# Second product of two chained MLP layers: passes outside, PSUM banks inside

## The edit

In both layers the loop over the three passes (hi x hi, hi x lo, lo x hi) goes outside, and the loop over the banks inside. Each bank still gets the same three matmuls in the same order, with the same start and stop flags; the waits for the bank of the tile before stand ahead of the first pass, and the signals that a bank is complete are given in the last pass.

```diff
--- before.py
+++ after.py
@@ -706,15 +706,15 @@
         def hidden_out(pe, T, f):
             n = FC * T + f
             pe.wait_ge(g_ready, n + 1)
-            for d in range(KC):
-                if f == 0 and T > 0:
-                    pe.wait_ge(y_free, KC * (T - 1) + d + 1)
-                wc = slice(DM + d * P, DM + d * P + P)
-                for i, (w, g) in enumerate(((w_hi, g_hi), (w_hi, g_lo), (w_lo, g_hi))):
+            for i, (w, g) in enumerate(((w_hi, g_hi), (w_hi, g_lo), (w_lo, g_hi))):
+                for d in range(KC):
+                    if f == 0 and T > 0 and i == 0:
+                        pe.wait_ge(y_free, KC * (T - 1) + d + 1)
+                    wc = slice(DM + d * P, DM + d * P + P)
                     last = nc.tensor.matmul(y_ps[d][:, 0:NT], w[:, f, wc], g[:, f % 2],
                                             start=(f == 0 and i == 0), stop=(f == FC - 1 and i == 2))
-                if f == FC - 1 and d < KC - 1:
-                    last.then_inc(y_ready, 1)
+                    if f == FC - 1 and i == 2 and d < KC - 1:
+                        last.then_inc(y_ready, 1)
             last.then_inc(g_free, 1)
 
         def output_copy(a, T):
@@ -1440,18 +1440,18 @@
 
             def hidden_out2(i, f):
                 pe.wait_ge(g2_ready, FC * i + f + 1)
-                for m in range(SUB2):
-                    if f == 0:
-                        if i:
-                            pe.wait_ge(y2_copied, SUB2 * (i - 1) + m + 1)
-                        else:
-                            pe.wait_ge(y_free, KC * (TILES - 1) + m + 1)
-                    gc = slice(m * P, m * P + P)
-                    for j, (g, w) in enumerate(((g2_hi, w_hi), (g2_hi, w_lo), (g2_lo, w_hi))):
+                for j, (g, w) in enumerate(((g2_hi, w_hi), (g2_hi, w_lo), (g2_lo, w_hi))):
+                    for m in range(SUB2):
+                        if f == 0 and j == 0:
+                            if i:
+                                pe.wait_ge(y2_copied, SUB2 * (i - 1) + m + 1)
+                            else:
+                                pe.wait_ge(y_free, KC * (TILES - 1) + m + 1)
+                        gc = slice(m * P, m * P + P)
                         last = nc.tensor.matmul(y_ps[m][:], g[:, f % 2, gc], w[:, f, DM:2 * DM],
                                                 start=(f == 0 and j == 0), stop=(f == FC - 1 and j == 2))
-                    if f == FC - 1 and m < SUB2 - 1:
-                        last.then_inc(y2_ready, 1)
+                        if f == FC - 1 and j == 2 and m < SUB2 - 1:
+                            last.then_inc(y2_ready, 1)
                 last.then_inc(g2_free, 1)
 
             keep_busy(pe, 6)
```

## What the kernel has to compute

```python
def _moe_ref(x, w_in, w_out):          # layer 1
    h = np.maximum(x @ w_in, 0.0)
    return (h * h @ w_out).astype(np.float32)

def _moe2_ref(x, w_in, w_out):         # layer 2
    h = x @ w_in
    g = np.maximum(h, 0.0) + np.log1p(np.exp(-np.abs(h)))
    return (g @ w_out).astype(np.float32)
```

## The kernel as it stood

| | |
|---|---|
| time, median of 3 | 905.18 us |
| the profiled execution | span 906.7 us; its own time is not listed apart, the three timed runs took 905.02, 905.18 and 906.31 us |
| PE busy (matmul) | 895.6 us, 99% of the span |
| PEld busy (weight load) | 837.6 us, 92% |
| DVE busy | 608.1 us, 67% |
| ACT busy | 440.2 us, 49% |
| POOL busy | 331.7 us, 37% |
| chain that ended last, PE's share | 94% |
| of it first product: layer 1 (L665), layer 2 (L1437) | 21%, 22% |
| of it second product: layer 1 (L714), layer 2 (L1451) | 21%, 22% |
| mean granted TensorE clock | 0.996 |

### Its profile

One profiled execution on the slowest core, in us unless ns is written; L12 is line 12 of the kernel. 1 busy time (PEld: TensorE's weight loads), 2 busy tenths in 40 slices (PEclk: granted clock), 3 DMA queues, 4 the chain that ended last, 5 costly groups with the idle time before them and its releaser, 6 DMA issues.

```text
span 906.7 us, 15100 instructions
## 1 busy us (share of the span) xinstructions
PE 895.6 (99%) x5875; PEld 837.6 (92%) x5875; DVE 608.1 (67%) x1058; ACT 440.2 (49%) x1073; POOL 331.7 (37%) x160
## 2 busy tenths in 40 slices
PE   9999899999999999999999999999999999999998
PEld 7888899999999999999999998999989999899897
DVE  4677767766765776645145977767767777677675
ACT  5557455644546445453466634434444434434433
POOL 8679978688585976856100000000000000000000
PEclk9999999999999999999999999999999999999999
DMA  9654142221414221100155400200200200200000
GB/s 313 220 192 146 44 163 85 73 83 67 151 71 137 84 71 42 45 27 1 57 153 168 117 1 1 70 1 1 70 1 0 71 1 1 70 1 1 36 1 35
DMA packets 22038, 65.15 MB, mean 72 GB/s; under 512 B 2272, under 2 KB 9440, under 8 KB 21968
## 3 DMA queue, kind: packets, MB, share of 16 engines
q1 hardware_dynamic: 21968, 64.20, 21.2%
HBM read 54.76 MB, written 9.44 MB: 71 GB/s over the span
## 4 chain that ended last, share of the span: by engine, by line
PE 94%; POOL 3%; DVE 1%; issue 1%; ACT 0%; DMA 0%; ACTq 0%; POOLq 0%; DVEq 0%
PE bank L1437 22%; PE bank L1451 22%; PE bank L665 21%; PE bank L714 21%; PE bank L290 2%; POOL prod L466 2%; PE bank L560 1%; POOL w_lo L743 1%; PE bank L608 1%; PE bank L487 1%; PE bank L633 1%; PE bank L299 0%; PE bank L377 0%; DMA qk_first<-in_qk_grp 0%; DVE w_lo L743 0%
## 5 line engine op out<-in xcount | busy, mean ns | idle before, releaser
L665 PE MATMUL bank<-x_hi,w_hi 128*128 128x288 f32 x508 | 155.1, 305 | 3.7 <-DVE g_lo L703 3.7
L466 POOL TENSOR_TENSOR prod<-sc,vt 128x1344 f32<-128x1344 f32 x42 | 134.8, 3236 | 59.1 <-DVE sc L454 50.5
L714 PE MATMUL bank<-g_hi,w_hi 128*128 128x288 f32 x512 | 151.5, 296 | 0.0
L714 PE MATMUL bank<-g_hi,w_lo 128*128 128x288 f32 x512 | 151.0, 295 | 0.0
L714 PE MATMUL bank<-g_lo,w_hi 128*128 128x288 f32 x512 | 150.9, 295 | 0.0
L703 DVE TENSOR_TENSOR g_lo<-bank,g_hi 128x288 fp32r<-128x288 f32 x128 | 58.1, 455 | 138.3 <-ACT g_hi L698 138.2
L665 PE MATMUL bank<-x_lo,w_hi 128*128 128x288 f32 x508 | 150.6, 297 | 0.0
L665 PE MATMUL bank<-x_hi,w_lo 128*128 128x288 f32 x508 | 150.5, 296 | 0.0
L1111 ACT ACTIVATE sp_abs<-bank 128x384 f32<-128x384 f32 x96 | 46.9, 489 | 194.4 <-PE bank L1437 194.3
L420 POOL TENSOR_TENSOR prod<-qt,kt 128x1344 f32<-128x1344 f32 x42 | 130.5, 3115 | 24.1 <-DVE sc L427 20.5
L1437 PE MATMUL bank<-x_lo,w_hi 128*128 128x384 f32 x384 | 129.9, 338 | 0.0
(11 more groups left out here) (110 smaller groups left out, 1632.9 us busy)
## 6 DMA issues: line engine op xcount, KB each, us to landing
w_raw<-in_w SPq DMA_DIRECT2D x32, 512.0 KB, 4.0
qk<-in_qk_grp SPq DMA_DIRECT2D x12, 576.0 KB, 4.8
kt<-in_k_loc SPq DMA_DIRECT2D x7, 960.0 KB, 4.8
vt<-in_v_loc SPq DMA_DIRECT2D x7, 960.0 KB, 4.8
vg<-in_v_grp SPq DMA_DIRECT2D x16, 320.0 KB, 3.5
x_scratch<-ys SPq DMA_DIRECT2D x32, 144.0 KB, 3.2
x_raw<-x_scratch SPq DMA_DIRECT2D x6, 768.0 KB, 4.6
out<-y SPq DMA_DIRECT2D x18, 256.0 KB, 2.0
```

The costliest lines, as they stand in the source:

```text
L466: nc.gpsimd.tensor_tensor(dst, pb, win, ALU.mult).then_inc(prod_ready[m % 2], 1)
L665: last = nc.tensor.matmul(h_ps[f % 2][:, 0:NT], w[:, f, wc], x[:, T % 2, kc], start=(kc == 0 and i == 0), stop=(kc == KC - 1 and i == 2))
L714: last = nc.tensor.matmul(y_ps[d][:, 0:NT], w[:, f, wc], g[:, f % 2], start=(f == 0 and i == 0), stop=(f == FC - 1 and i == 2))
```

## A guess before measuring

The prediction took TensorE to bound both layers (busy 99% of the span, 94% of the chain that ended last). Zero for the steady part, 2.7 + 0.5 = 3.2 us slower gave 908.3 us, range 904.6 to 910.5.

## Measured

| | before | after |
|---|---|---|
| time, median of 18 runs on each side | 905.1 us | 908.0 us |
| profiled execution: time, span | span 906.7 us | 907.74 us, 905.9 us |
| PE busy | 895.6 us | 894.5 us |
| mean granted TensorE clock | 0.996 | 0.996 |

The account below looks back on a forecast made before the run.

Parts of the forecast that it names:

- A matmul costs the same into either bank: Second products, both layers: start to start 0.23 us inside a bank and across a change of bank, so zero change.
- the steady part: The stream of matmuls away from the tile ends: no matmul or weight load taken away, counted as zero.
- The strongest way to the other side: Second products: alternating banks gain 5 ns on each of 2,400 matmuls, 12 us, giving 896 us; faster by over 0.2%: chance 0.10.
- The wait at the tile ends of layer 2: TensorE waits for a bank freed late, about 0.55 us at each of 5 tile ends, 2.7 us.
- ScalarE's delay: Layer 2's tile ends: copies start later and run back to back, next activation reached 0.5 to 0.7 us later.
- the slack: Layer 2's tile ends: 0.07 us from the bank freed at 574.69 to TensorE's weight load at 574.76.
- The end of the program: Layer 2's last tile: copies end about 0.5 us later, and with them the last store; +0.5 us.
- the sum: Whole kernel: 2.7 us at layer 2's tile ends plus 0.5 us at the last tile, 3.2 us slower.
- Layer 1 pays nothing: Layer 1's tile ends: copies of 288 columns, about 0.4 us each, their delay expected to fit in slack; no cost.

## Review

### Why the prediction was right

**The outcome.** The order cost 2.9 us (908.0 us after 905.1, ratio 1.003). In the traces 2.1 us of it lie at the ends of layer 2's tiles, where TensorE then waits, and 0.9 us behind the last matmul. The cause is that all banks of a tile now become complete at the end of its last chunk, so that ScalarE's copies out of PSUM begin 0.93 us later. With no matmul moved and only the two "bank complete" signals of a layer-2 tile given that late, the kernel took 908.91 us, the kernel before beside it 905.82; with the old order put back in the last chunk alone it took 905.75 beside 905.82.

**A matmul costs the same into either bank: right.** The prediction read 0.23 us from start to start inside a bank and across banks, and counted nothing for the steady part. Inside the new passes, where every matmul changes the bank, it is 0.23 us again, and the tiles of layer 1 kept their lengths to 0.01 us. The strongest way to the other side, 5 ns gained on each of 2,400 matmuls, did not occur; the 0.23 us stayed. The Trainium skill ("TensorE: Matmul & The Clock Gate", A second HAM failure mode: psum-queue depth-cycling) tells of a kernel whose cycling through PSUM banks let the engine idle briefly between groups, so that its clock swung between the two levels. Nothing of that kind is seen here: the mean granted clock was 0.996 before and after, and the matmuls inside a tile still followed each other without a gap.

**The wait at the tile ends of layer 2: the mechanism right, its size too large.** The prediction let ScalarE come late to its next activation, VectorE free the first product's bank late behind it, and TensorE wait for that bank: 0.55 us at each of 5 tile ends, 2.7 us. Measured were 0.37 and four times 0.43, 2.1 us. ScalarE's delay, 0.5 us at the first tile end and 0.55 at the other four, lay in the lower part of the predicted 0.5 to 0.7. The mis-sized term was the slack: the prediction took the 0.07 us between VectorE's end (574.69) and TensorE's early weight load (574.76) as the deadline. The deadline is the matmul behind it, at 574.99. In the changed kernel the load goes out together with its matmul, 0.05 us after VectorE's end (571.50, 571.55). So the slack was 574.99 - 574.69 - 0.05 = 0.25 us; and after such a late start the next matmul comes 0.28 us later instead of 0.18, which adds 0.10. VectorE was 0.52 us late at the first tile end: 0.52 - 0.25 + 0.10 = 0.37 us; at the others 0.58, which gives 0.43. Past the slack each further delay is paid in full: with ScalarE's copies held back another 0.47 us, every tile grew by another 0.46 or 0.47 us. And with the copies moved to VectorE, which idles there for 3.12 us in the kernel before, the tiles fell back to 67.31 us though the banks came as late as ever.

**The end of the program: sign and copies right, the stores left out.** Predicted +0.5 us, as the last tile's three copies end later and the last store with them; measured +0.88. The last copy did end 0.57 us later. The other 0.30 us are in the stores, for which the sum had no term: issued closer together, 0.49 us apart instead of 0.64 and 0.70, the last of the three landed 2.30 us after its issue instead of 1.99. Three stores of 0.26 MB keep the DMA full for 2.1 us, at about 400 GB/s in most of it, and they start when bank 0 is copied. In eleven kernels with three stores the end came 3.68 to 3.75 us after the first issue; with the first of the three left out it came 3.03 us after the first of the other two. In the kernel before the last store alone gives the same end as the first one with the bytes behind it, so there nothing was lost by queueing. The Trainium skill ("DMA: Bandwidth & Descriptors", Where 436 GB/s comes from) gives 435 GB/s for the 16 ports of SBUF together and about 358 GB/s per core as what binds a transfer between HBM and SBUF. The 400 of this trace, of one core that stores from SBUF to HBM, lie under the first and above the second, so the 358 did not bind here; whether the ports did, no run shows.

**Layer 1 pays nothing: right.** It was expected from no row, only from shorter copies. With the new order in layer 1 alone the tiles kept their lengths, and in the changed kernel at least 0.21 us of slack were left behind the late copies at each of the seven tile ends that another tile of layer 1 follows. The prediction gave the slack no number, though the trace of the kernel before holds it: at least 0.76 us at these tile ends, of which the delay took about 0.56. The zero was right, but it was expected and not read.

**The sum came out close because two errors met, which is luck.** The mechanism was right, two sizes were not: the tile ends were 0.6 us too dear (2.7 for 2.1), the end 0.4 us too cheap (0.5 for 0.9): 3.2 predicted, 3.0 in the trace, 2.9 in the times.

### What to carry to other kernels

Ordering an accumulation over several PSUM banks pass by pass costs nothing in the stream of matmuls where that stream is as dense as here, but it makes all banks complete together; keep the last chunk bank by bank, so that the copies out and the stores start early and stay spread (with that chunk alone put back the kernel took 905.75 us beside 905.82). Ask what the engine that copies has to do next: the price at a tile's end was its next activation, and moving the copies to an engine that idles there removed it. At a program's end look at when the first store starts and how close the next ones follow, not only at the last copy. A last chunk that begins with the hi part can start before the lo part is there, and the bank-by-bank order allows this too if the wait is split: that saved 0.38 us in the trace, too little to be seen in the times (905.16 us beside 905.09).

### What the runs showed beyond that

- The list of waits gave 0.7 us for stalls that cost 2.1 us by the distances between starts, because the modelled end of a matmul (0.39 us for one that is followed after 0.23) covers the beginning of each wait.
- The start of the program varied by 3.8 us between executions (117.0 to 120.8 us), more than the change cost, while everything behind it repeated within 0.02 us a tile. Kernels that differ by 0.1 to 0.4 us can be told apart there, and not by the times, though each has one trace alone.
- Three ScalarE copies of 128x512 take 0.60 us each and start 0.48 to 0.49 us apart when they have nothing to wait for.
